# Two chained networks after attention: from two stages one behind the other to one interleaved stage

### Which function is being tuned?

```python
# q [2, 12288, 128], kv [2, 384, 32, 128], w_sr [128, 128]
kv_pool = kv.reshape(B, H // 4, 4, W // 4, 4, C).mean(axis=(2, 4))
k = v = kv_pool.reshape(B, -1, C) @ w_sr              # 768 keys
a = softmax(q @ k.transpose(0, 2, 1) / sqrt(C))
x = (a @ v).reshape(B * S, D)

h = x @ moe_w_in                                      # [128, 2048]
x = (h * np.cos(h)) @ moe_w_out                       # [2048, 128]

h = x @ moe2_w_in
y = (h * (1.0 / (1.0 + np.exp(-1.702 * h)))) @ moe2_w_out
```

### What does the change do?

Both networks run as one stage. In slot s, TensorE issues up1 of pair s, down2 of pair s - 14, up2 of pair s - 12 and down1 of pair s - 3. All of the four weights are held in SBUF as high and low parts, so that every down product is a split one. The room comes from `x_all`, which is gone: attention writes x to a scratch in DRAM chunk by chunk, and the networks read it back, also chunk by chunk. The first network's output goes straight from PSUM into the split operand of the second. GpSimd splits the weights during attention and then rounds and subtracts all of g1. h1 has two PSUM buffers instead of three, h2 one instead of two, y1 and y2 one each instead of two. The sigmoid form of Gelu is replaced by Silu with a scale of 1.702, with w2_out divided by 1.702 ahead.

The core of the diff (declarations, DMA issue and weight loading are cut):

```diff
+    BODY = 2 * PAIRS
+    DOWN1 = 3
+    UP2 = 12
+    DOWN2 = 14
+    SLOTS2 = STEPS + DOWN2
+    HEAD2 = BODY
+    TAIL2 = (SLOTS2 - HEAD2) % BODY + BODY
+    GELU = 1.702
...
-    h1 = [banks(0, PAIR), banks(2, PAIR), banks(4, PAIR)]
-    y1_ps = [banks(6, TOK), banks(7, TOK)]
-    h2 = [banks(0, PAIR), banks(2, PAIR)]
-    y2_ps = [banks(4, TOK), banks(5, TOK)]
+    h1 = [banks(0, PAIR), banks(2, PAIR)]
+    h2 = banks(4, PAIR)
+    y1_ps = banks(6, TOK)
+    y2_ps = banks(7, TOK)
...
+    def within(r, p, lag):
+        return not isinstance(r, int) or 0 <= r * BODY + p - lag < STEPS
... GpSimd
+            def round_x1(c, n, loads):
+                pool.wait_ge(x1_loaded[n], 16 * loads)
+                pool.sem_inc(x1_taken, 1)
+                nc.gpsimd.tensor_copy(x1_hi[n][:, :], x1_raw[n][:, :]).then_inc(x1_hi_ready, 1)
+            def split_g1(i, p):
+                for k in range(2):
+                    t = slice(k * TOK, (k + 1) * TOK)
+                    pool.wait_ge(g1_ready, i * 2 + (k + 1))
+                    pool.sem_inc(g1_taken, 1)
+                    nc.gpsimd.tensor_copy(g1_hi[p % 4][:, t],
+                                          g1[p % 4][:, t]).then_inc(g1_hi_ready, 1)
+                    pool.wait_ge(g1_hi_ready, i * 2 + (k + 1))
+                    nc.gpsimd.tensor_tensor(g1_lo[p % 4][:, t], g1[p % 4][:, t],
+                                            g1_hi[p % 4][:, t].bitcast(F32),
                                             ALU.subtract).then_inc(g1_lo_ready, 1)
... TensorE
+            def up1(s, p, c):
+                if p % PAIRS == 0:
+                    pe.wait_ge(x1_split, c + 1)
+                if not (isinstance(s, int) and s < 2):
+                    pe.wait_ge(g1_ready, s * 2 - 2)
...
+            def down1(i, p, c):
+                if p % PAIRS == 0 and not (isinstance(i, int) and i == 0):
+                    pe.wait_ge(x2_split, c)
                 for k in range(2):
+                    pe.wait_ge(g1_lo_ready, i * 2 + (k + 1))
...
+            def up2(j, p, c):
+                if p % PAIRS == 0:
+                    pe.wait_ge(x2_split, c + 1)
+                if not (isinstance(j, int) and j == 0):
+                    pe.wait_ge(g2_ready, j)
...
+            def down2(m, p, c):
...
+                pe.wait_ge(g2_lo_ready, m + 1)
...
+            for r, p in steps(pe, SLOTS2, BODY, HEAD2, TAIL2):
+                if within(r, p, 0) and not (isinstance(r, int) and r * BODY + p < 2):
+                    up1(r * BODY + p, p, r * 2 + p // PAIRS)
+                if within(r, p, DOWN2):
+                    down2(r * BODY + (p - DOWN2), (p - DOWN2) % BODY, r * 2 + (p - DOWN2) // PAIRS)
+                if within(r, p, UP2):
+                    up2(r * BODY + (p - UP2), (p - UP2) % BODY, r * 2 + (p - UP2) // PAIRS)
+                if within(r, p, DOWN1):
+                    down1(r * BODY + (p - DOWN1), (p - DOWN1) % BODY, r * 2 + (p - DOWN1) // PAIRS)
... ScalarE
+            def gelu(j, p):
+                act.wait_ge(h2_ready, j + 1)
+                nc.scalar.activation(g2_hi[p % 2][:, :], h2, ACT.Silu, scale=GELU)
+                nc.scalar.activation(g2[p % 2][:, :], h2, ACT.Silu,
+                                     scale=GELU).then_inc(g2_ready, 1)
...
+            nc.scalar.activation(silu_probe[:, :], half_pi[:, :], ACT.Silu)
+            for r, p in steps(act, SLOTS2, BODY, HEAD2, TAIL2):
...
+                if within(r, p, UP2 + 1):
+                    gelu(r * BODY + (p - UP2 - 1), (p - UP2 - 1) % BODY)
+                if p % PAIRS == DOWN1 and within(r, p, DOWN1 + PAIRS):
+                    c = (p - DOWN1 - PAIRS) // PAIRS
+                    round_x2(r * 2 + c, c % 2)
+                if within(r, p, 1):
+                    cosine(r * BODY + (p - 1), (p - 1) % BODY)
+                if within(r, p, 0) and not (static and r * BODY + p == 0):
+                    count_turns(r * BODY + p, p)
... VectorE
+            for r, p in steps(dve, SLOTS2, BODY, HEAD2, TAIL2):
+                static = isinstance(r, int)
+                if within(r, p, UP2 + 1):
+                    lower_g2(r * BODY + (p - UP2 - 1), (p - UP2 - 1) % BODY)
+                if p % PAIRS == DOWN1 and within(r, p, DOWN1 + PAIRS):
+                    c = (p - DOWN1 - PAIRS) // PAIRS
+                    split_x2(r * 2 + c, c % 2)
+                if within(r, p, 1):
+                    multiply(r * BODY + (p - 1), (p - 1) % BODY)
+                if within(r, p, 0):
+                    reduce_angle(r * BODY + p, p)
...
```

More of the change, by code:

```diff
@@ L112, in put @@
         return t
[L114 to L120, removed]
+    w_hi = put("w_hi", [P, 4 * F], F32R)
+    w_lo = put("w_lo", [P, 4 * F], F32R)
     ident = put("ident", [P, P], F32)
     half_pi = put("half_pi", [P, 1], F32)
-    one = put("one", [P, 1], F32)
+    unscale = put("unscale", [P, 1], F32)
+    silu_probe = put("silu_probe", [P, 1], F32)
     row_mean = put("row_mean", [P, P // R], F32)
+    x_out = [put(f"x_out{n}", [P, TOK], F32) for n in range(2)]
+    kv_at = place[0]
+    kv_all = put("kv_all", [P, HT * W * C], F32)
+    kv_end = place[0]
+    place[0] = kv_at
+    w_raw = put("w_raw", [P, 4 * F], F32)
+    place[0] = kv_at
+    g1_at = place[0]
+    g1 = [put(f"g1_{n}", [P, PAIR], F32) for n in range(4)]
+    place[0] = g1_at
+    g1_lo = [put(f"g1_lo{n}", [P, PAIR], F32R) for n in range(4)]
+    place[0] = g1_at
+    turns = [put(f"turns{n}", [P, PAIR], I32) for n in range(4)]
+    g1_hi = [put(f"g1_hi{n}", [P, PAIR], F32R) for n in range(4)]
+    x1_at = place[0]
+    x1_raw = [put(f"x1_raw{n}", [P, TOK], F32) for n in range(2)]
+    place[0] = x1_at
+    x1_lo = [put(f"x1_lo{n}", [P, TOK], F32R) for n in range(2)]
+    x1_hi = [put(f"x1_hi{n}", [P, TOK], F32R) for n in range(2)]
+    assert place[0] <= kv_end
+    place[0] = kv_end
     shared = place[0]
@@ L157, in attention_and_networks @@
[L157 to L169, removed]
@@ L183, in attention_and_networks @@
[L183 to L192, removed]
+    place[0] = shared
+    g2_at = place[0]
+    g2 = [put(f"g2_{n}", [P, PAIR], F32) for n in range(2)]
@@ L220, in attention_and_networks @@
     w_sr_loaded = sem("w_sr_loaded")
-    w1_in_loaded = sem("w1_in_loaded")
-    w1_out_loaded = sem("w1_out_loaded")
-    w1_plain_loaded = sem("w1_plain_loaded")
+    raw_loaded = [sem(f"raw_loaded{n}") for n in range(4)]
+    unscale_made = sem("unscale_made")
+    unscaled = sem("unscaled")
+    w_hi_ready = sem("w_hi_ready")
+    w_split = sem("w_split")
+    x1_saved = [sem(f"x1_saved{n}") for n in range(2)]
+    x1_loaded = [sem(f"x1_loaded{n}") for n in range(2)]
     fold_done_pool = sem("fold_done_pool")
@@ L338, in _ @@
                 load_queries(c, c % 2)
+                if c >= 5:
+                    save_x1(c - 5, (c - 5) % 2)
             load_windows(3)
[L340 to L344, removed]
+            with sp.Fori(0, 6) as r:
@@ L355, in _ @@
-            sp.dma_start(w2_in_raw[:, :], w2_in).then_inc(w2_loaded, 16)
-            sp.dma_start(w2_out_raw[:, :].rearrange("p (t c) -> p t c", c=C),
-                         w2_out.rearrange("(t p) c -> p t c", p=P)).then_inc(w2_loaded, 16)
+            for n, c in enumerate(range(22, 26)):
+                load_queries(c, c % 2)
+                save_x1(c - 5, (c - 5) % 2)
+                load_weight((3, 0, 1, 2)[n])
+            with sp.Fori(0, (CHUNKS - 26) // 2) as r:
+                for n in range(2):
+                    load_queries(r * 2 + (n + 26), n)
+                    save_x1(r * 2 + (n + 21), 1 - n)
@@ new lines, in _, with load_next, store_y @@
+            sp.wait_ge(w_split, WEIGHT_PIECES)
+            for c in range(2):
+                sp.wait_ge(x1_saved[c], 16)
+                load_x1(c, c)
+            for c in range(CHUNKS - 5, CHUNKS):
+                save_x1(c, c % 2)
+            def load_next(c, n):
+                sp.wait_ge(h1_ready, c * PAIRS + PAIRS)
+                load_x1(c + 2, n)
+            def store_y(c, n):
+                sp.wait_ge(y_blocks_ready, c + 1)
+                for j in range(P // BLK):
+                    part = y_blocks[n][j * BLK:(j + 1) * BLK, :]
+                    sp.dma_start(out_chunks[c, j],
+                                 part.rearrange("a (m c) -> a m c",
+                                                c=BLK)).then_inc(stored[n], 16)
@@ L359, in _ @@
             for n in range(2):
-                sp.sem_inc(stored[n], LOADS)
-            with sp.Fori(0, CHUNKS // 2) as r:
+                sp.wait_ge(x1_saved[n], 16 * (CHUNKS // 2))
+            for c in range(2):
+                load_next(c, c)
+            with sp.Fori(0, CHUNKS // 2 - 2) as r:
                 for n in range(2):
[L363 to L368, removed]
+                    load_next(r * 2 + (n + 2), n)
+                    store_y(r * 2 + n, n)
@@ L369, in _ @@
+            for c in range(CHUNKS - 4, CHUNKS):
+                store_y(c, c % 2)
```

(62 more changed lines are left out.)

421 lines of the change are left out of this document (129 added, 292 removed).

### Where does the old version spend its time?

One profiled execution on the slowest core, in us unless ns is written; L12 is line 12 of the kernel. 1 busy time (PEld: TensorE's weight loads), 2 busy tenths in 40 slices (PEclk: granted clock), 3 DMA queues, 4 the chain that ended last, 5 costly groups with the idle time before them and its releaser, 6 DMA issues.

```text
span 2824.9 us, 40532 instructions
## 1 busy us (share of the span) xinstructions
PE 2733.8 (97%) x13150; PEld 2221.6 (79%) x13150; DVE 2114.8 (75%) x2828; ACT 2167.4 (77%) x2676; POOL 1198.2 (42%) x693
## 2 busy tenths in 40 slices
PE   7999999989999999999999999999999999999999
PEld 7999899967666767676667776788888888888887
DVE  6998989879999999999999998545455554555444
ACT  4777777778888888888888888777777777777776
POOL 3886455557666667676666776000000000000000
PEclk9999999999999999999999999999999999999999
DMA  7211111000000000000000000000000000000000
GB/s 184 49 24 35 39 26 22 15 30 1 0 0 0 0 0 0 0 0 0 0 0 0 0 1 1 8 11 15 11 11 11 13 13 11 11 11 15 11 11 15
DMA packets 207431, 42.79 MB, mean 15 GB/s; under 512 B 203040, under 2 KB 203680, under 8 KB 206496
## 3 DMA queue, kind: packets, MB, share of 16 engines
q1 hardware_dynamic: 207392, 42.30, 7.7%
HBM read 29.69 MB, written 12.58 MB: 15 GB/s over the span
## 4 chain that ended last, share of the span: by engine, by line
PE 68%; issue 11%; DVE 9%; POOL 6%; ACT 5%; SPq 0%; DMA 0%; POOLq 0%; DVEq 0%; ACTq 0%
PE psum L480 21%; PE psum L482 20%; PE psum L481 20%; PE psum L649 6%; POOL probs L422 5%; DVE g L984 4%; DVE g L1010 2%; DVE x_lo L990 2%; ACT turns L800 2%; ACT g L820 2%; PE psum L584 2%; ACT g_hi L807 1%; POOL g_lo L457 0%; DMA x_all<-in_kv 0%; SPq L316 0%
## 5 line engine op out<-in xcount | busy, mean ns | idle before, releaser
L1061 DVE TENSOR_TENSOR g_lo<-g,g_hi 128x1024 fp32r<-128x1024 f32 x384 | 470.5, 1225 | 522.8 <-ACT g_hi L847 520.2
L457 POOL TENSOR_TENSOR g_lo<-g,g_hi 128x1024 fp32r<-128x1024 f32 x287 | 689.1, 2418 | 352.5 <-ACT g_hi L807 348.8
L480 PE MATMUL psum<-x_hi,w_in_lo 128*128 128x512 f32 x1536 | 648.8, 422 | 64.9 <-DVE g L1010 58.6
L844 ACT ACTIVATE g<-psum 128x1024 f32<-128x1024 f32 x384 | 394.6, 1028 | 304.9 <-PE psum L482 303.6
L481 PE MATMUL psum<-x_lo,w_in_hi 128*128 128x512 f32 x1536 | 604.2, 393 | 0.0
L482 PE MATMUL psum<-x_hi,w_in_hi 128*128 128x512 f32 x1536 | 603.2, 393 | 0.0
L984 DVE SCALAR_TENSOR_TENSOR g<-turns,psum 128x1024 f32<-128x1024 int32 x384 | 466.7, 1215 | 99.7 <-ACT turns L800 94.5
L482 PE MATMUL psum<-g_hi,w_out_hi 128*128 128x512 f32 x1344 | 529.7, 394 | 0.0
L480 PE MATMUL psum<-g_hi,w_out_lo 128*128 128x512 f32 x1344 | 526.9, 392 | 2.6 <-POOL g_lo L457 2.0
L481 PE MATMUL psum<-g_lo,w_out_hi 128*128 128x512 f32 x1344 | 528.4, 393 | 0.0
L1010 DVE TENSOR_TENSOR g<-psum,g 128x512 f32<-128x512 f32 x768 | 491.1, 680 | 1.8 <-ACT g L820 1.8
(11 more groups left out here) (83 smaller groups left out, 3709.1 us busy)
## 6 DMA issues: line engine op xcount, KB each, us to landing
q_blocks<-in_q SPq DMA_DIRECT2D x192, 64.0 KB, 2.2
out<-y_blocks SPq DMA_DIRECT2D x192, 64.0 KB, 1.8
x_all<-in_kv SPq DMA_DIRECT2D x4, 1536.0 KB, 11.9
x_all<-in_kv SPq DMA_DIRECT2D x5, 1024.0 KB, 7.3
x_all<-in_kv SPq DMA_DIRECT2D x2, 512.0 KB, 9.0
x_all<-in_moe_w_in SPq DMA_DIRECT2D x1, 1024.0 KB, 5.5
w_in_raw<-in_moe_w_in SPq DMA_DIRECT2D x1, 1024.0 KB, 4.9
w_out_sb<-in_moe_w_out SPq DMA_DIRECT2D x2, 128.0 KB, 9.4
```

What stands on the lines that cost most here:

```text
L457: nc.gpsimd.tensor_tensor(g1_lo[d % 6][:, :], g1[d % 6][:, :], g1_hi[d % 4][:, :].bitcast(F32), ALU.subtract).then_inc(g1_lo_ready, 1)
L480: nc.tensor.matmul(dst, w_lo, x_hi, start=start, stop=False)
L844: nc.scalar.activation(g2[p % 2][:, :], h2[p % 2], ACT.Gelu_apprx_sigmoid)
L1061: nc.vector.tensor_tensor(g2_lo[p % 2][:, :], g2[p % 2][:, :], g2_hi[p % 4][:, :].bitcast(F32), ALU.subtract).then_inc(g2_lo_ready, 1)
```

### How long did it take before?

| | |
|---|---|
| time, median of 3 | 2827.06 us (2826.92 to 2828.55) |
| the profiled execution | 2826.58 us, its span 2824.9 us |
| TensorE matmul busy | 2733.8 us, 97% |
| VectorE, ScalarE, GpSimd busy | 75%, 77%, 42% |
| granted clock of TensorE over the span | 0.998 |
| a plain matmul's records in the first network (L649) | 0.59 us each, 4 for two matmuls |
| turns, ScalarE, 128x1024 (L800) | 1.02 us |
| angle, VectorE, 128x1024 (L984) | 1.22 us |
| one load of ScalarE's function table (L844) | 1.28 us |
| stages, by their first instructions | attention to about 580 us, first network to about 1762 us, then the second |

### What happened to the run time?

The kernel now needs 1.7% less time.

The interleaved kernel takes 2779.49 us (median of 4, 2778.91 to 2781.16) against 2827.26 us (2826.92 to 2828.55): ratio 0.9831, 95% interval [0.9814, 0.9848]. The forecast was 2765 us within 2725 to 2880. The profiled execution has a span of 2779.4 us.

The account below looks back on a forecast made before the run. The prediction took TensorE to bound both networks, with stalls in the first. Attention 580 us, 12 first slots 48, 372 full slots at 5.62 us 2091 and 14 last slots 48 made about 2765 us, range 2725 to 2880.

Parts of the forecast that it names:

- attention 580: Attention, ahead of the networks' stage: stays as before, up to about 580 us.
- first slots: The 12 slots in which only the first network runs: at GpSimd's 4 us each, 48 us.
- full slots: The 372 slots in which both networks run: 5.62 us each, at TensorE's pace, 2091 us.
- last slots: The last 14 slots: up product plus two Silus on the single h2 buffer, 3.5 us each, 48 us.
- stalls in the first network: First network before the change: bound by TensorE with stalls, 24.53 us a chunk.
- the exclusion of the two engines: Second network's 1.23 us VectorE subtraction beside busy GpSimd: takes perhaps 0.9 us from GpSimd, which then needs 5.2 to 5.4 us.
- TensorE sets the slot: Full slots: 24 split matmuls a pair per network, 5.47 us together, about 5.6 with slower spacing; other engines fit.
- the slower spacing of the first network: Matmul spacing seen in the first network before: lifts both networks' matmuls from 5.47 to about 5.6 us a pair.
- The drain: The last 14 slots, paced by up product plus two Silus on the single h2 buffer (3.5 us): 48 us.
- The strongest way to end slower: Full slots: exclusion costs GpSimd and VectorE the whole 1.23 us, waits enter the loop; slot 6.0 us, time 2905 us.
- The smaller risk: ScalarE: if Sin and Silu need different tables, two loads of 1.28 us a slot; time past 3200 us.

### Why was the prediction right?

The forecast was 2765 us and a gain of 62 us; the change gave 48 us (2827.3 to 2779.5 us). Its four terms, attention 580, first slots 48, full slots 2091 and last slots 48 us, make 2767 us; in the profiled execution they took 574.7, 51.7, 2094.2 and 58.8 us. So it hardly lives on errors that cancel, and most of what is off is the last slots. The chances fit less well: 0.66 for faster and 0.05 for the same. The gain of 1.7% (1.5 to 1.9% with the noise) is clear, but it is under 2%, which counts as the same here.

**The main cause.** In the kernel before, a chunk of the first network cost 24.53 us. 1.49 us of that was a stall: once a chunk VectorE subtracted two SBUF operands for the low part of x1, and as GpSimd was at work on SBUF the operation took 2.91 us instead of 0.68. VectorE, busy for 92% of the time, couldn't make that up, and TensorE waited for the next g1. With that subtraction alone moved to GpSimd, the kernel before took 2761.2 us, 67 us less, and 23.04 us a chunk. A further 0.64 us a chunk came from the plain matmuls: 0.86 us each against three at 0.233 us. The interleaved stage has 5.66 us a slot for both networks, in which VectorE is busy for about three quarters, and the same subtraction takes 0.69 us. The forecast had this gain without naming it: it spoke of stalls in the first network but not of their cause, counted the new slot from matmuls alone, and gave the exclusion of the two engines only as a cost of the new kernel, not as the stall of the old one. So the gain came from freeing VectorE and from the dearer matmuls going, and not from anything that only interleaving can give: with the subtraction on GpSimd and weights and moving operands at equal offsets the kernel before took 2733.4 us, and the interleaved one with equal offsets and two smaller edits 2723.1 us.

**What it gave back.** Of 2.13 us a chunk, 0.51 us went to a wider spacing of the second network's matmuls (233.3 ns against 228.0 before), and 0.47 us to waits of TensorE. Once a chunk it waits for x2's low part, and this comes late because VectorE, which works in program order, stands idle for 3.3 us at x1's low part until GpSimd has rounded the next x1. No run moves that rounding, so what it would give is open; with the pad and x2's low part put ahead of g2's, 32 us came of the order. 1.16 us a chunk are left, 55.7 us in all; 7.7 us more come from the start, and filling and draining takes 18 us.

**Point by point.**

- TensorE sets the slot, at 5.62 us: right, 5.66 us measured. TensorE was busy for 497.8 of 500 us. The forecast took the slower spacing of the first network for its 5.6 us as a hedge and had no reason for it, so that part was luck. It goes with the place of the operands in SBUF: with one pad that puts weights and moving operands at equal offsets, the spacing went from 233.3 to 226.8 ns.
- The first 12 slots go at GpSimd's pace, 48 us: right, 51.7 us to the second network's first activation, 3.8 to 3.9 us a pair.
- Attention stays at 580 us: 574.7 us. I had not counted that the first up products no longer wait for its end.
- The drain, 48 us: this term was too small. It took 58.8 us from the last turn count. With the second network's last up products on two buffers the kernel gained 5.3 us, so the single h2 buffer is a part of it; what the rest is was not separated.
- VectorE and GpSimd exclude each other and it costs GpSimd 0.9 us a slot, 5.2 to 5.4 us in all: the mechanism is there, the sum was too high. VectorE's g2 subtraction took 1.67 us instead of 1.23, GpSimd's subtractions 1.41 us, and GpSimd was busy for 4.17 us of a slot, where its operations take about 3.9 us undisturbed (two casts of 0.61 us, two subtractions of 1.30 and an eighth of a rounding): some 0.3 us went to the exclusion, not 0.9. The Trainium skill, page "SBUF — State Buffer", section "Who interferes with whom", has the rule: a VectorE instruction with two SBUF inputs contends with a GpSimd instruction that reads SBUF. The trace agrees, 2.91 against 0.68 us before.
- The strongest way to end slower was the same exclusion entering the loop, at 6.0 us a slot. It was nearer than a GpSimd at 74% suggests. With one more 0.6 us cast a pair the kernel took 2815 us, with two 3060 us, slower than before. But the loss didn't come as a longer slot each time: GpSimd fell behind and TensorE waited once a chunk, 4.0 us with two casts, and ran at a granted clock of 1.2 GHz for 6.8 us, which cost 2.4 us more.
- The smaller risk, that Sin and Silu need different tables: they share one. With the sigmoid form of Gelu in place of Silu, ScalarE loads a table twice a slot (1.28 us each) and the kernel took 3168 us. So without the change of function interleaving would have cost 12% instead of gaining. The forecast's more than 3200 us for such a case was slightly high. The Trainium skill, page "ScalarE: Activation LUTs", section "What ACT_TABLE_LOAD costs", gives about 1283 ns for a load; the loads here took 1283 ns in the mean, so the trace agrees.

**What stays open.** Why equal offsets let matmuls follow each other 6.5 ns sooner, and modulo what size they must be equal, was not tried. The kernel before with the offsets made equal and the subtraction left on VectorE spreads over 2755 to 2784 us. In its profiled execution VectorE's subtraction and GpSimd's next operation start within 0.03 us of each other, and the stall is there in 27 of 48 chunks; what tips it in a given chunk wasn't seen.

### What carries over to other kernels?

When a VectorE operation with two SBUF inputs takes several times its usual duration beside GpSimd, try it on GpSimd before restructuring: here that was worth 67 us and the whole restructuring 48 us. Sum every engine's work per period, not TensorE's alone, and take a contended duration as the outcome of who starts first, which any change of pace may turn over. When an engine waits for a late result, look at what the engine that makes it was standing at: here VectorE stood idle at an operation that nobody needed yet, in front of one that TensorE waited for. Once TensorE has no idle time left, read the spacing of its matmuls at equal shapes in different stages; where it differs, look at where the operands lie.

### What did the runs show of the hardware?

- The start offsets of weights and moving operand in SBUF matter, one against the other. With fp32r matmuls of 128x512, 233.3 ns from one to the next where the tensors of the weights lie at 0 and those of the moving operands at 704 or 736 bytes (modulo 2048, within the kernel's SBUF region), 226.8 ns in the same kernel with a pad of 1312 bytes that puts both at 0, and 226.7 ns with both at 704. A weight tile starts at a multiple of 512 bytes within its tensor, so what is equal is equal modulo 512; nothing else was tried. The granted clock was 1.00 in both steady stretches, 2.4 GHz.
- A plain fp32 matmul of 128x512 costs 0.86 us where three fp32r ones cost 0.70.
- The wait of a VectorE subtraction for GpSimd is locked to the period: 2.89 to 2.93 us in each of 29 chunks, 1.00 to 1.02 us in each of 31 when TensorE's chunk got 2.2 us shorter. Where the two engines' operations started within 0.03 us of each other, it was all or nothing: 0.68 us in 18 chunks, with the GpSimd operation at 2.95 instead of 2.41 us, and 2.96 to 2.99 us in 27.
- With a wait of TensorE of 3.5 us once a chunk (130.9 us in 37, two more casts on GpSimd), the granted clock fell to 1.2 GHz for 6.8 us each time; with one of 1.0 us once a chunk (43.2 us in 43, the pad alone) it stayed at 1.00, 2.4 GHz.
- Making x2's low part ahead of g2's on VectorE was worth 0.4 us while the matmuls followed one another every 233.3 ns and 32 us when they did every 226.8 ns.
